# One transfer of 96 rows for each chunk of x, clearing of rows 96 to 127 only, and five warm-up products

**Profiler page.** One profiled execution on the slowest core, in us unless ns is written; L12 is line 12 of the kernel. 1 busy time (PEld: TensorE's weight loads), 2 busy tenths in 40 slices (PEclk: granted clock), 3 DMA queues, 4 the chain that ended last, 5 costly groups with the idle time before them and its releaser, 6 DMA issues.

```text
span 1005.3 us, 16115 instructions
## 1 busy us (share of the span) xinstructions
PE 997.5 (99%) x6022; PEld 879.1 (87%) x6022; DVE 623.6 (62%) x1099; ACT 614.1 (61%) x1112; POOL 266.5 (27%) x204
## 2 busy tenths in 40 slices
PE   9999999999999999999999999999999999999998
PEld 4677888888898898888888889889889888989998
DVE  1888666666656666665666666665666666566532
ACT  4778666556656656655655655665665665565554
POOL 1123553222222222222222222222222222223220
PEclk9999999999999999999999999999999999999999
DMA  8883110100200100200100010010020010010000
GB/s 230 259 248 110 58 43 7 53 1 6 53 1 7 53 2 6 53 1 1 40 20 1 6 54 1 6 53 2 6 53 1 6 54 1 1 27 1 1 22 17
DMA packets 25260, 39.27 MB, mean 39 GB/s; under 512 B 3439, under 2 KB 16634, under 8 KB 25182
## 3 DMA queue, kind: packets, MB, share of 16 engines
q1 hardware_dynamic: 25182, 38.25, 13.3%
HBM read 25.76 MB, written 12.47 MB: 38 GB/s over the span
## 4 chain that ended last, share of the span: by engine, by line
PE 96%; DVE 1%; DMA 1%; ACT 1%; issue 0%; SPq 0%; ACTq 0%; DVEq 0%
PE p_h L464 25%; PE p_y2a L464 14%; PE p_y2b L464 14%; PE p_eo L464 13%; PE p_y1a L464 13%; PE p_y1b L464 13%; PE p_se L464 1%; PE p_so L464 1%; DVE h L949 1%; DMA alternating_sums<-m_row 1%; DMA x_raw<-x 0%; DMA stage_scratch<-wraw 0%; DVE g_lo L888 0%; DVE e_full L924 0%; DVE h L895 0%
## 5 line engine op out<-in xcount | busy, mean ns | idle before, releaser
L426 POOL TENSOR_TENSOR g_lo<-g,g_hi 128x512 fp32r<-128x512 f32 x176 | 228.6, 1299 | 623.9 <-DVE g_lo L888 621.1
L771 ACT ACTIVATE g<-p_h 128x512 f32<-128x512 f32 (+1 forms) x184 | 109.6, 596 | 329.7 <-PE p_h L464 329.7
L924 DVE SCALAR_TENSOR_TENSOR e_full<-xm,w1m,p_eo 128x256 f32<-128x256 f32 x183 | 87.8, 480 | 314.9 <-PE p_eo L464 314.8
L949 DVE SCALAR_TENSOR_TENSOR h<-a,h 128x512 f32<-128x512 f32 (+1 forms) x192 | 236.6, 1232 | 0.3 <-ACT a L763 0.3
L464 PE MATMUL p_h<-y_hi,wi_hi 128*128 128x512 f32 (+1 forms) x368 | 144.3, 392 | 0.8 <-ACT y_hi L786 0.8
L464 PE MATMUL p_h<-y_hi,wi_lo 128*128 128x512 f32 (+1 forms) x368 | 144.0, 391 | 0.0
L464 PE MATMUL p_h<-y_lo,wi_hi 128*128 128x512 f32 (+1 forms) x368 | 142.2, 392 | 0.0
L757 ACT ACTIVATE a<-h,half 128x512 f32<-128x512 f32 (+1 forms) x192 | 136.9, 713 | 3.1 <-DVE h L895 3.1
L888 DVE TENSOR_TENSOR g_lo<-h,g_hi 128x512 fp32r<-128x512 f32 (+1 forms) x192 | 132.8, 692 | 6.0 <-ACT g_hi L749 4.4
L778 ACT CAST g_hi<-g 128x512 fp32r<-128x512 f32 (+1 forms) x192 | 117.6, 612 | 5.4
L763 ACT ACTIVATE a<-a 128x512 f32<-128x512 f32 (+1 forms) x192 | 119.1, 620 | 0.0
(11 more groups left out here) (126 smaller groups left out, 2058.1 us busy)
## 6 DMA issues: line engine op xcount, KB each, us to landing
z<-stage_scratch SPq DMA_DIRECT2D x24, 256.0 KB, 3.6
out<-y_out SPq DMA_DIRECT2D x42, 128.0 KB, 2.3
x_raw<-x SPq DMA_DIRECT2D x16, 256.0 KB, 5.2
tw<-twid SPq DMA_DIRECT2D x24, 128.0 KB, 3.5
stage_scratch<-s SPq DMA_DIRECT2D x8, 384.0 KB, 3.9
wi_raw<-w_in SPq DMA_DIRECT2D x4, 512.0 KB, 8.1
wo_raw<-w_out SPq DMA_DIRECT2D x4, 512.0 KB, 6.8
wraw<-w_in SPq DMA_DIRECT2D x4, 512.0 KB, 4.7
```

What stands on the lines that cost most here:

```text
L426: nc.gpsimd.tensor_tensor(g2_lo[l2 % 2][:, 0:w], g2[l2 % 2][:, 0:w], f32(g2_hi[l2 % 2][:, 0:w]), ALU.subtract).then_inc(g2_lo_done, 1)
L771: nc.scalar.activation(g2[n2 % 2][:, 0:w], h2_bank(n2)[:, 0:w], ACT.Prelu, alpha=0.01).then_inc(g2_done, 1)
L924: nc.vector.scalar_tensor_tensor(e_full[n % 2][:], xm[:], w1m[:, f:f + 1], eo_bank(n)[:, 0:PAIRS], ALU.mult, ALU.add).then_inc(e_done, 1)
L949: nc.vector.scalar_tensor_tensor(h1[m % 4][:, 0:w], a1[m % 2][:, 0:w], 1.0, h1[m % 4][:, 0:w], ALU.min, ALU.max).then_inc(g1_done, 1)
```

**Timings so far.**

- time, median of 3 runs: 1006.83 us (1006.32 to 1008.92)
- the profiled execution: time, span: 1007.11 us, 1005.3 us
- TensorE busy: 997.5 us (99%)
- VectorE, ScalarE, GpSimd busy: 623.6, 614.1, 266.5 us
- chain that ended last: TensorE 96%, VectorE 1%, DMA 1%, ScalarE 1%
- moved by DMA: 39.27 MB

**Reference program.**

```python
def _attn_ref(x):                         # x: (2, 3008, 256)
    X = np.fft.fft(x, axis=1)
    X = np.fft.fft(X, axis=2)
    return X.real.astype(np.float32)

def _moe_ref(x, w_in, w_out):             # w_in: (256, 2048), w_out: (2048, 256)
    h = x @ w_in
    g = np.where(h >= 1, h, np.where(h <= -1, 0.0, (h + 1) ** 2 / 4.0))
    return (g @ w_out).astype(np.float32)

def _moe2_ref(x, w_in, w_out):
    h = x @ w_in
    g = np.maximum(0.01 * h, h)
    return (g @ w_out).astype(np.float32)
```

**Change tried.** A chunk of x is loaded by one transfer instead of two. For batch 0 it has 96 rows: rows 94 and 95 are the next rows of x, and the zero rows of `f_raw` meet them. Only partitions 96 to 127 are cleared, no transfer waits for the clearing any more, and TensorE waits for it ahead of each chunk of batch 0. Five warm-up products run instead of seven.

```diff
-XCUT = 64
-WARM = 7
+PAD = 96
+WARM = 5
...
-            def load_x_top(c):
+            def load_x(c):
                 bt, i, b = c // NCH, c % NCH, c % NCH
+                rows = PAD if bt == 0 else NB
                 if bt == 1:
                     sp.wait_ge(st1_done, i + 1)
-                sp.dma_start(x_raw[b][0:XCUT, :, :], x_v[bt * NB:bt * NB + XCUT,
-                                                         i * CH:(i + 1) * CH, :]).then_inc(x_in[b], 16)
-
-            def load_x_rest(c):
-                bt, i, b = c // NCH, c % NCH, c % NCH
-                if bt == 0:
-                    sp.wait_ge(x_pad[b % 2], b // 2 + 1)
-                sp.dma_start(x_raw[b][XCUT:NB, :, :], x_v[bt * NB + XCUT:(bt + 1) * NB,
-                                                          i * CH:(i + 1) * CH, :]).then_inc(x_in[b], 16)
-
-            def load_x(c):
-                load_x_top(c)
-                load_x_rest(c)
+                sp.dma_start(x_raw[b][0:rows, :, :],
+                             x_v[bt * NB:bt * NB + rows, i * CH:(i + 1) * CH, :]).then_inc(x_in[b], 16)
...
-            load_x_top(0)
             for c in range(NCH):
-                if c + 1 < NCH:
-                    load_x_top(c + 1)
-                load_x_rest(c)
+                load_x(c)
...
             for b in range(1, NCH, 2):
-                nc.gpsimd.memset(x_raw[b][R1:P, :, :], 0.0).then_inc(x_pad[1], 1)
+                nc.gpsimd.memset(x_raw[b][PAD:P, :, :], 0.0).then_inc(x_pad[1], 1)
...
             def stage1(c):
-                pe.wait_ge(x_in[c % NCH], 32 * (c // NCH) + 32)
+                if c < NCH:
+                    pe.wait_ge(x_pad[c % 2], c // 2 + 1)
+                pe.wait_ge(x_in[c % NCH], 16 * (c // NCH) + 16)
...
             for b in range(0, NCH, 2):
-                nc.vector.memset(x_raw[b][R1:P, :, :], 0.0).then_inc(x_pad[0], 1)
+                nc.vector.memset(x_raw[b][PAD:P, :, :], 0.0).then_inc(x_pad[0], 1)
```

**Effect.** The edit cost 3.9% of the run time.

The changed kernel takes 1046.45 us (median of 4 runs, 1045.77 to 1046.76), the kernel before 1007.11 us beside it (median of 4). The ratio is 1.0387, with a 95% interval of 1.0369 to 1.0405: 39 us slower. The profiled execution took 1046.13 us with a span of 1044.3 us, against a span of 1005.3 us before.

The account below looks back on a forecast made before the run. TensorE was taken to set the time. Stage 1 ending 0.6 to 0.9 us earlier plus perhaps 0.2 to 0.4 from batch 1's issues made about 1.0 us: 1005.8 us predicted, range 1004.6 to 1007.4.

Parts of the forecast that it names:

- Dropping two of seven warm-up products lets stage 1 start 1.08 us earlier: Kernel start: four of fourteen warm-up passes go; the last four start at 5.62, stage 1 at 6.70, freeing 1.08 us.
- The first stage-1 products then run at the slower pace: Start of stage 1: products run at the slower pace for some 0.4 us, giving back about 0.2, leaving 0.85 us.
- The data can follow: Batch 0 loads: chunk 0 stands behind 384 KB instead of 632 KB, expected about 1 us earlier, near 5.5.
- For batch 1, one issue instead of two wins another 0.2 to 0.4 us: Batch 1 loads: the first issue takes 0.47 us ahead of the 4.15 us landing; perhaps 0.2 to 0.4 us won.
- All later work is TensorE at a fixed pace and merely shifts: After batch 1's first chunk: later work is TensorE at a fixed pace and only shifts; no further gain or loss.
- The way named to the slower side: Kernel start: chunk 0 late, TensorE idles after five products, slow pace for some 4 us of stage 1; 1008.5 us.
- The rest of the sum: Terms besides batch 1's issue saving: stage 1 of batch 0 ends 0.6 to 0.9 us earlier, unless weights delay the last store.

**Why the prediction was wrong.**

The prediction was 1005.8 us, about 1 us faster; the kernel took 1046.45 us. The direction was wrong because of one step: the price of batch 1's transfers.

**The main cause.** For batch 1 a chunk of x is now one transfer of 94 rows, where it was 64 and 30. The 94-row transfer runs on two of the sixteen DMA engines: where only it and what waited behind it was left to move, from 62 to 66 us, the share of the sixteen DMA engines that was busy was 0.13 and the rate 53 GB/s; the kernel before had a share of 0.96 and 281 GB/s from 62 to 64 us. The kernel before with this one part of the change took 1048.57 us. The changed kernel with 64 and 30 rows put back for batch 1 alone took 1005.83 us, and with 96 rows in one transfer 1006.65 us. With two transfers of 47 rows for each batch-1 chunk, x went through one engine (share 0.06, 26 GB/s) and the kernel took 1104.5 us.

The Trainium skill states such a rule, in "DMA: Bandwidth & Descriptors", section "Why a DMA increments its semaphore by 16 and not by 1": a transfer that SyncE issues runs on the largest count of engines up to 16 that divides its slowest dimension, and on the lowest-numbered ones of the core. That gives two engines for 94 rows, one for 47 and sixteen for 96. The traces agree on the counts: shares of 0.13 for 94 rows, 0.06 for 47, and 1.04 for batch 0's 96 rows from 3.5 to 4 us of the changed kernel. Which engines they were no run here shows; that two 47-row transfers shared one fits the rule.

**How 39 us come of it.** Two engines carry all of batch 1's x, 8 times 376 KB or 3.08 MB, and their two sixteenths of everything else. Between 24 and 130 us the changed kernel moved 14.57 MB, so the two had 3.08 MB and 2/16 of 11.5 MB, together 4.5 MB; at 53 GB/s that is an estimate of 85 us, from the first load at 31.64 us to about 117 us. The trace bears the estimate out: in stretches of 5 us from 30 to 115 us the DMA share was never below 0.13, but for 0.09 from 65 to 70, and from 116 to 117 us it was 0.00. TensorE took up the last chunk of batch 1 at 124.3 us, where it was 85.2 us before: 39 us later, and the span grew by 39.0 us. The stretch of batch 1's stage 1 had been hidden under TensorE's work and became the limit of the kernel. Of the 39.0 us, 10.5 are a longer busy time of TensorE (1008.0 against 997.5 us), in stretches where the granted clock stood at 0.50 to 0.91 after gaps; the other 28.5 us are idle time. The lower clock follows the gaps and isn't a second cause: with 64 and 30 rows put back it was 1.00 from 20 to 90 us.

Point by point:

- Dropping two of seven warm-up products lets stage 1 start 1.08 us earlier: right. The first stage-1 product moved from 6.70 to 5.62 us.
- The first stage-1 products then run at the slower pace and give back some 0.2 us, which leaves 0.85: right in kind, with a size that varies between kernels: 1.08 us freed became 0.57 or 1.09. The end of stage 1 on TensorE moved from 20.62 to 20.05 us in the changed kernel, and to 19.53 us with 64 and 30 rows put back for batch 1.
- The data can follow, chunk 0 landing near 5.5 us: right. The first weight load of stage 1, which stands behind the wait for chunk 0, came at 5.25 us; TensorE went on straight after warm-up and took the second chunk without a wait for its transfer.
- For batch 1, one issue instead of two wins another 0.2 to 0.4 us: this is the step that failed. It took the 4.15 us from issue to landing as given and priced only SyncE's 0.47 us. The first chunk of batch 1 was issued at 31.64 us and released TensorE at 42.04, 10.4 us later, against 4.7 us before (33.21 to 37.92); at 53 GB/s the 376 KB alone are an estimate of 7.3 us for each of the eight chunks. The row counts stood in the diff, 96 for batch 0 and 94 for batch 1; nothing was asked about how they spread over the engines.
- All later work is TensorE at a fixed pace and merely shifts: wrong for the stretch to 124 us, where TensorE stood idle far more than before. Before, the DMA engines were busy for 0.75 to 1.04 of the time from 30 to 70 us, so this stretch had little room for transfers that use the engines worse.
- The way named to the slower side, TensorE idle between warm-up and chunk 0 for a time of 1008.5 us, did not happen; the loss came from a part that the forecast had counted as a gain.

The rest of the sum is borne out in direction, less surely in size. With 64 and 30 rows put back for batch 1, the rest of the change gained 1.7 us (1005.83 against 1007.54 us, ratio 0.9983, interval 0.9973 to 0.9993), where 0.6 to 0.9 us had been forecast for it. With 96 rows for batch 1, which needed two small loads more, no gain was measured (ratio 0.9999, interval 0.9989 to 1.0008), so the gain hoped for from one issue instead of two isn't shown by any run.

**What to carry to other kernels.**

When a diff changes the shape of a transfer, ask how its rows divide over the sixteen engines before pricing its issue: here 94 rows in one piece cost some 40 us that 96 rows, or 64 and 30, did not. In a trace, the sign is a DMA share that sits at a small multiple of a sixteenth with a transfer in flight and work waiting for it. Padding to 96 rows, with zero weights against the extra ones, cost nothing that the measurements show where the rows can be read. Where they can't, as at the end of x, start two rows earlier (1006.65 us here) or cut the transfer into pieces such as 64 and 30 rows (1005.83 us).

**What the runs showed of the hardware.**

- Read from the shares, one DMA engine moved 26 to 26.5 GB/s of x: 53 GB/s at a share of 0.13 (94 rows, two engines), 26 at 0.06 (47 rows, one engine). Two 47-row transfers shared one engine instead of taking two.
- A narrow transfer slows wide ones behind it in the same queue, and even their issue: a stage-1 store's issue took up to 7.59 us of SyncE's time, 1.26 us at most before. That the issue waits for the two engines to take up their part is inferred from the times (7.3 us for one chunk at 53 GB/s); no run separates it.
- In the changed kernel, TensorE's granted clock stood at 0.50 in the stretch from 41 to 46 us, after 5.49 us of idle time that ended at 42.04 us: the level of 1.2 GHz instead of 2.4. The timeline shows the pair of products there, which takes 1.02 us where the granted clock is 1.00:

```profile
36.27 0.28 PE L451 MATMUL p_h<-xo_hi,w1o_lo 128*128 128x256 f32 x1
42.04 2.07 PE L451 MATMUL p_y2a<-x_raw,f_raw 128*128 128x512 f32 x2 [5.49 <-DMA x_raw<-x]
```
